# GpSimd drains before its gathers and in the last expert tiles, and the scale lookup moves ahead of the gather

**Profiler page.** One profiled execution on the slowest core, in us unless ns is written; L12 is line 12 of the kernel. 1 busy time (PEld: TensorE's weight loads), 2 busy tenths in 40 slices (PEclk: granted clock), 3 DMA queues, 4 the chain that ended last, 5 costly groups with the idle time before them and its releaser, 6 DMA issues.

```text
span 870.4 us, 18998 instructions
## 1 busy us (share of the span) xinstructions
PE 843.3 (97%) x6992; PEld 708.1 (81%) x6993; DVE 388.6 (45%) x770; ACT 257.2 (30%) x387; POOL 207.9 (24%) x334
## 2 busy tenths in 40 slices
PE   8998998999999999999999999999989999999994
PEld 5898897888888888888888888997768888888883
DVE  5786896311132432333223432477772324525421
ACT  4565444111131113211131111326251213323310
POOL 5775300831003110212001000001123223332331
PEclk9999999999999999999999999999999999999997
DMA  9986743411032210313022110107411116116100
GB/s 261 255 241 165 230 149 112 157 30 19 1 117 42 41 21 28 99 30 60 0 72 48 24 24 0 50 1 267 183 47 48 38 46 229 42 48 223 41 25 18
DMA packets 85350, 76.93 MB, mean 88 GB/s; under 512 B 43822, under 2 KB 70062, under 8 KB 85296
## 3 DMA queue, kind: packets, MB, share of 16 engines
q1 hardware_dynamic: 78448, 53.59, 21.2%
q0 software_dynamic: 6560, 22.56, 8.2%
q10 hardware_dynamic: 288, 0.02, 0.0%
HBM read 54.11 MB, written 14.70 MB: 79 GB/s over the span
## 4 chain that ended last, share of the span: by engine, by line
PE 90%; DVE 3%; issue 2%; DMA 2%; ACT 1%; POOL 0%; POOLq 0%; ACTq 0%; DVEq 0%; SPq 0%
PE bank L1435 34%; PE bank L1454 15%; PE bank L1652 11%; PE bank L1624 11%; PE bank L1406 4%; PE bank L1324 4%; PE bank L1351 4%; PE bank L1639 2%; PE bank L1388 1%; PE bank L1516 1%; DMA e_w<-w 1%; PE bank L1306 1%; PE bank L1476 1%; DMA y_rows<-y_sb 1%; PE bank L1362 1%
## 5 line engine op out<-in xcount | busy, mean ns | idle before, releaser
L1070 DVE TENSOR_TENSOR prod<-silu,bank 128x512 f32<-128x512 f32 x48 | 32.9, 685 | 188.9 <-PE bank L1435 188.9
L1435 PE MATMUL bank<-x_hi,wg_hi 128*128 128x512 f32 (+1 forms) x240 | 90.9, 379 | 0.0
L1435 PE MATMUL bank<-x_hi,wg_lo 128*128 128x512 f32 (+1 forms) x240 | 88.4, 368 | 0.0
L1435 PE MATMUL bank<-x_lo,wg_hi 128*128 128x512 f32 (+1 forms) x240 | 88.3, 368 | 0.0
L1435 PE MATMUL bank<-x_hi,wv_hi 128*128 128x512 f32 (+1 forms) x240 | 88.3, 368 | 0.0
L1435 PE MATMUL bank<-x_lo,wv_hi 128*128 128x512 f32 (+1 forms) x240 | 88.3, 368 | 0.0
L1435 PE MATMUL bank<-x_hi,wv_lo 128*128 128x512 f32 (+1 forms) x240 | 88.2, 368 | 0.0
L708 ACT ACTIVATE silu<-bank 128x512 f32<-128x512 f32 x48 | 28.7, 598 | 174.6 <-PE bank L1435 174.6
L1454 PE MATMUL bank<-wo_hi,h_lo 128*128 128x512 f32 x192 | 74.7, 389 | 0.0
L1454 PE MATMUL bank<-wo_hi,h_hi 128*128 128x512 f32 x192 | 74.7, 389 | 0.0
L1454 PE MATMUL bank<-wo_lo,h_hi 128*128 128x512 f32 x192 | 74.7, 389 | 0.0
(11 more groups left out here) (252 smaller groups left out, 1638.3 us busy)
## 6 DMA issues: line engine op xcount, KB each, us to landing
e_w<-w SPq DMA_DIRECT2D x32, 512.0 KB, 5.5
stage<-w_out POOLq DMA_DIRECT2D x16, 384.0 KB, 4.2
y_rows<-y_sb SPq DMA_DIRECT2D x18, 256.0 KB, 2.1
k_sb<-kT SPq DMA_DIRECT2D x16, 256.0 KB, 4.9
v_sb<-v SPq DMA_DIRECT2D x16, 256.0 KB, 4.6
q_sb<-qT SPq DMA_DIRECT2D x16, 256.0 KB, 3.8
x_rows<-x_sb SPq DMA_DIRECT2D x16, 256.0 KB, 3.8
x_in<-x_rows SPq DMA_DIRECT2D x4, 1024.0 KB, 5.7
```

Source lines behind the costliest of these rows:

```text
L1070: dve.tensor_tensor(both(prod[:]), both(silu[:]), bank[V_BANK][:], ALU.mult).then_inc(prod_ready, 1)
L1435: mm = pe.matmul(acc[:, 0:width], w[:, k, cols], x[:, k, 0:width], start=(k == 0 and i == 0), stop=(k == KC - 1 and i == 2))
```

**Old kernel.**

- time, median of 3 runs: 874.77 us (872.42 to 877.68)
- profiled execution, its own time: 872.07 us
- its span: 870.4 us
- busy: TensorE matmul, VectorE, ScalarE, GpSimd: 97%, 45%, 30%, 24%
- granted TensorE clock, mean: 0.994

**Computes.**

```python
def _attn_ref(q, k, v, w_phi):            # 4 x 8 heads, 576 tokens, width 64, 128 features
    q_p, k_p = (phi(q), phi(k))
    kv = np.einsum('bhsf,bhsd->bhfd', k_p, v)
    ...
    return (num / den).astype(np.float32)

def _moe_ref(x, w_gate, w_val, w_out):    # 512 -> 1536 -> 512
    g = x @ w_gate
    silu = g * (1.0 / (1.0 + np.exp(-g)))
    val = x @ w_val
    return (silu * val @ w_out).astype(np.float32)

def _moe2_ref(x, w_gate, w_output_gate, w1, w2):   # 8 experts, 512 -> 1024 -> 512
    logits = x @ w_gate
    e_idx = np.argmax(logits, axis=1)
    ...
    for e in range(E):
        mask = e_idx == e
        h = np.maximum(x[mask] @ w1[e], 0.0)
        ye = h @ w2[e]
        out[mask] = gate_w[mask, None] * eom[mask, e, None] * ye
```

**Patch.** GpSimd executes a drain instruction once ahead of the first gather, and once in each tile from 16 on, after the previous scatter has landed. The loop over tiles is split in two for this. In all tiles of the loops the gather for tile t + 2 is issued after tile t's scale lookup and no longer ahead of the wait for the previous scatter.

```diff
@@ -587,6 +587,7 @@
                         pool.wait_ge(x_joined, 2 * k)
+            pool.drain()
             pool.wait_ge(early_ready, 1)
@@ -615,15 +616,17 @@
-            def tile(t):
-                gather_ahead(t)
+            def tile(t, drained):
                 pool.wait_ge(o_out, alone(pool, t * 16))
+                if drained:
+                    pool.drain()
                 col = pool.value_load(table[0:1, bass.ds(t + T_COL, 1)], min_val=0, max_val=PLACES - 1)
                 pool.tensor_copy(row_out[:], place_rows[:, bass.ds(col, 1)]).then_inc(ro_ready, 1)
                 pool.tensor_copy(scale_row[:], scale_at[:, bass.ds(col, 1)]).then_inc(sr_ready, 1)
                 pool.wait_ge(ro_ready, alone(pool, t - 1))
                 pool.wait_ge(sr_ready, alone(pool, t - 1))
                 scale_lookup(scale_rows, NT, scale_row[:, 0:1])
+                gather_ahead(t)
                 scatter(t, row_out[:, 0:1])
@@ -633,8 +636,10 @@
-            with pool.Fori(2, tiles) as t:
-                tile(t)
+            with pool.Fori(2, TILES - 2) as t:
+                tile(t, False)
+            with pool.Fori(TILES - 2, tiles) as t:
+                tile(t, True)
```

**After the run.** Run time went down by 0.84%.

| | before | after |
|---|---|---|
| time, median of 8 runs each | 874.28 us | 867.63 us |
| ratio | | 0.9916, 95% interval 0.9890 to 0.9943 |
| span of the profiled execution | 870.4 us | 864.3 us |

A forecast was written before the change was run, and what follows sets the result against it. TensorE was taken to set the pace in the second-layer tiles, GpSimd the end from the last scale lookup on. 0.45 + 5, about 5.5 us off 874.8, gave 869.3 us, range 865.8 to 875.2.

The forecast's parts named there:

- a shorter end of the program: After the last scatter: drains ahead of the end take most of some 7.3 us of wait off, an estimated 5 us.
- a scale lookup that is no longer late: Last tile: the scale, 0.46 us behind TensorE's last matmul, comes several microseconds sooner in the new order; worth about 0.45 us.
- a fixed closing of the program: Rival for the end: drains do not shorten it, only 0.45 us is left, about 874.3 us; within 0.5% had 0.39.
- several microseconds of slack: Tiles 16 to 19: the drains sit beside TensorE work with this much slack; no cost in the sum.
- The way to a slower kernel: A few weight-loading tiles: late gathers stall TensorE 1 to 3 us each; with slow first drain about 880 us; slower 0.09.

**Why the prediction was right.**

The prediction said about 5.5 us faster, 869.3 us: an estimated 5 us from a shorter end of the program, once drains have cleared GpSimd's DMAs before it, and 0.45 us from a scale lookup that is no longer late. Measured were 867.63 us, 6.7 us faster, in the range of 865.8 to 875.2. The mechanism was right; the terms were less so than their sum. The end gave 2.5 us more than estimated, the lookup 0.25 us less, and a wait of 0.93 us had been left out, so part of the agreement is luck.

**The main cause is the backlog of GpSimd's DMAs, shown.** Between the end of the last scatter's issue and the end of the span lay 9.53 us before and 2.04 us after, 7.49 us less. In that stretch every kernel, the one before too, has a drain of GpSimd at the close of the program (line 77). It took 7.747 us before and 0.291 us after the change, and its length goes by the GpSimd DMAs that no earlier drain has cleared, about 0.08 us for each:

| kernel | DMAs left for the end | closing drain | from the last scatter's issue to the end |
|---|---|---|---|
| before | 94 | 7.747 us | 9.53 us |
| new order alone, no drain | 94 | 7.747 us | 9.49 us |
| first drain alone | 62 | 5.114 us | 6.89 us |
| drains in the tiles alone | 3 | 0.291 us | 2.04 us |
| changed kernel | 3 | 0.291 us | 2.04 us |
| drain in every tile | 3 | 0.291 us | 2.06 us |
| all drains, gather ahead of them | 2 | 0.216 us | 1.94 us |

The drains put in show the same price: 0.29 us with 3 DMAs before them, 0.70 with 8, 2.68 with 32, 4.13 with 50, 6.77 with 82; (6.77 - 0.29) / 79 is 0.082 us each, and (7.747 - 0.291) / 91 of the closing drain is 0.082 too. The prediction saw 9.5 us with no row of work, took off 2.2 us for a landing, and gave 5 of the 7.3 us left to an "if". It need not have been one: the trace of the kernel before holds the closing drain of 7.75 us, which the chain of waits does not list. Nor is it a fixed closing of the program, the prediction's rival: it shrinks with the count.

**The lookup's share was mis-sized.** The prediction took the whole 0.46 us by which the scale came after the last matmul. With the order changed alone the scaling still began 0.29 us after that matmul, by VectorE's own way from the semaphore to the work; it had been 0.49. So it is worth 0.20 us; the time of that kernel, at a ratio of 0.9998 (0.9969 to 1.0028), is too coarse to show so little.

**The drains were not all hidden.** The prediction gave those in the tiles several microseconds of slack. Three of the four took 0.29 us and were hidden. The first, in tile 16, cleared 50 DMAs in 4.13 us; the gather behind it came late, and TensorE lost 0.93 us. With a drain in every tile that wait went away, at 0.04 us over the kernel before in the last fifteen tiles. The drain ahead of the first gather fell into GpSimd's idle time of 78 us and cost nothing.

**The new order matters, but for another reason than the one foreseen.** The prediction wanted the order for the last scale alone. With all drains and the gather ahead of them as before, the drains in the tiles took 2.0 to 5.4 us, the last scale was 3.7 us late, and the kernel ran at 0.9990 (0.9967 to 1.0012) of the time before, though its end took only 1.94 us. A drain waits for DMAs in flight too: three of these four ended about 0.5 us after the last packet of the gather ahead of them. In the changed kernel the drain stands right behind the landing of the previous scatter, with nothing in flight. The trace with the gather ahead accounts for a gain of 3.1 us; why the other executions of that kernel, at a lower granted clock, kept less is open.

**The way to a slower kernel did not come.** The prediction feared that in tiles with weight loads, which delay the scatter, the gather, now behind that scatter and the lookup, would land too late. In such a tile it went out at 737.24 us and TensorE's turn at 741.65 waited for nothing.

The sum from the two profiled executions: -7.49 (end) - 0.20 (scale) + 0.93 (wait at tile 17) + 0.64 = -6.1 us, the difference of the spans. The 0.64 us arose before the loop, where the same turn starts between 653.2 and 655.9 us in six profiled executions, of kernels with and without the drains; it is no effect of the change.

**What to carry to other kernels.**

Read the stretch between the last row of work and the end of the span as a stage of its own, and look there for drains by their line: the chain of waits does not list them. If GpSimd issued many DMAs, clear them with drains where it idles anyway, the first one early, so that no late one finds a long backlog. Put a drain where no DMA is in flight: ahead of the next gather, not behind it.

**What was unexpected of the hardware.**

A drain's price goes by the number of GpSimd's DMAs and not by their bytes: 32 loads of 384 KB took 2.68 us (0.084 each), 50 gathers, lookups and scatters 4.13 us (0.083 each). Their packets fit less well: the trace has 2560 ahead of the first drain and 3232 between it and the second, 1.05 and 1.28 ns for each. The Trainium skill, "VectorE: DVE Perf Modes", section "The DRAIN you can't avoid", gives the runtime's own drain instructions a constant of about 12 ns on all engines. That the drains in these rows are the runtime's own is not shown. Those at the close of the program took 8 ns on ScalarE and 13 ns on SyncE, but 216 to 7747 ns on GpSimd, and those put in on GpSimd 291 to 6767 ns; for GpSimd the measurement decides.

With the drains in the tiles alone, a wait of 3.3 us of TensorE cost 5.06 us, because half the clock (1.2 of 2.4 GHz) was granted after it: 0.50 for 1.6 us and 0.73 in the 3 us behind make up 1.6 of the 1.8 us; after the changed kernel's wait of under 1 us the clock stayed at 1.00. The Trainium skill, "TensorE: Matmul & The Clock Gate", Part 1, says that the throttled state is the default and that activity releases it; the trace agrees, with 0.50 after the idle stretch.
